# A gated recurrence, a convolution and an MLP on one core: the first gate product of a stretch, weight loads in the lead-in, masks by halves and one block of scores moved

## The chip, the cores and the metric

The kernel runs on one core of a Trainium2 chip. The time is the device time of one execution in microseconds (us), the median of three runs. The engines are TensorE (PE; its weight loads are PEld), VectorE (DVE), ScalarE (ACT), GpSimd (POOL) and SyncE (SP, which issues DMAs). Each has its own queue of instructions in program order, and they wait for each other by semaphores.

## What is computed

Four batches, eight heads, 768 tokens, head size 48, all float32. A recurrence per head, then a gated convolution MLP, then a layer norm MLP with a residual:

```python
state = alpha[:, :, t, :, None] * state + np.einsum('bhd,bhe->bhde', k[:, :, t], v[:, :, t])
y[:, :, t] = np.einsum('bhd,bhde->bhe', q[:, :, t], state)
...
h = np.maximum(x @ w_in, 0.0)                      # 384 -> 1024
gate = 1.0 / (1.0 + np.exp(-conv_out))             # conv over 3 tokens, per channel
x = h * gate @ w_out                               # 1024 -> 384
...
xn = (x - mu) / np.sqrt(var + 1e-06) * g_ln
return x + np.maximum(xn @ w_ch1, 0.0) @ w_ch2     # 384 -> 1536 -> 384
```

## The kernel before

Each float32 operand of the MLPs is split into a high part (fp32r) and a low rest, and a product is three products: high x high, low x high, high x low. The recurrence is done by chunks of 128 tokens, 24 in all (n = 0 to 23): the decays' running products ("a", DVE scans, then "inv", four reciprocals), the decayed queries and keys ("qk"), the scores on TensorE ("sc"), copied by ACT and masked by POOL in two halves (even heads, odd heads), the outputs ("out"), the turned keys ("kt"), the update of the state ("upd"), the new state and the split of the output into xt_hi and xt_lo ("x").

The MLPs run in eight **stretches** (g = 0 to 7, the loop `window(g)`) of 384 tokens. The first phase has tiles f = 0 to 7 of 128 hidden channels:

- `hid` f: nine products into a PSUM bank; ACT writes h (relu) and the middle tap into cv; DVE adds the two outer taps (L861, tap 0 and tap 2; the second depends on the first).
- `gate` f: ACT's sigmoid (L676), then on DVE the product h x cv (L868), the cast to g_hi (L872) and the rest g_lo (L874).
- `proj` f, up to three tiles later: nine products with w_out into three banks (bank5 to bank7), six with g_hi (L1072, L1073), three with g_lo (L1077).

After proj(7) follow `cx` (ACT copies the banks to x2_hi at L680, DVE makes x2_lo), then the second phase with z and proj2 tiles (f = 0 to 11) in the same manner, with w_ch1 and w_ch2 and relu in place of the gate. The order of all work is written out by hand: `window` lists the MLP tiles and, in `beside`, what of the recurrence stands behind which tile; every engine walks the same plan and does its share. In stretch 0 chunks 4, 5 and 6 are done, in stretch 1 chunks 7 to 9 and so on; stretch 7 has none left. So chunk 6, the seventh, has its scores behind proj2(6) of stretch 0.

Ahead of stretch 0 stands the **lead-in** with chunks 0 to 3. There the ACT queue also issues the weight loads ("stage", 384 KB each for w_out, w_ch1, w_ch2, in numbered pieces OUT, CH1, CH2), and ACT and POOL split the weights ("piece"). For w_ch1 TensorE first takes a piece's mean ("mean", L1139), which needs the load, and DVE centres it ("centre"). The masks are waited for at the head of the products from scores to outputs:

```python
pe.wait_ge(scores_masked, 2 * n + 2)
for p in range(NP):
    from_values(2 * p, Q, 3 * p + 1, not carried, False)
for p in range(NP):
    from_values(2 * p, 0, 3 * p, False, False)
    from_values(2 * p + 1, REST, 3 * p + 2, False, False)
```

Each such product fills a strip of 32 columns of the array, chosen by the third argument modulo 4.

## Time and profile before

| | |
|---|---|
| median of 3 runs (lowest to highest) | 634.61 us (634.34 to 636.75) |
| the profiled execution | 634.52 us, its span 632.8 us |
| PE busy | 617.7 us (98%) |
| DVE busy | 509.2 us (80%) |
| ACT busy | 248.1 us (39%) |
| POOL busy | 94.4 us (15%) |
| chain that ended last | PE 83%, DVE 8%, SPq 3%, DMA 2%, ACT 2%, issue 2% |
| granted TensorE clock | 1.0 in all of the span |

The span runs from the first to the last instruction; 1.7 us lie around it. Matmuls overlap in the profile (one takes some 0.34 us, the next starts about 0.17 us after it), so an idle time that a row names is shorter than the time lost: the step from start to start tells that. An entry in square brackets at a row's end is the engine's idle time before it and who ended it.

### The profile page before, as it was taken

To read this page: it belongs to the slowest core of one execution; us is meant where nothing else is said; L and a number is where in the kernel's file an instruction comes from. 1 tells how busy PE (TensorE), PEld (TensorE's weight loads), DVE (VectorE), ACT (ScalarE), POOL (GpSimd) and SP (SyncE) were. 2 spreads that over 40 slices of the span, in tenths; PEclk is the share of its full clock that TensorE was granted. 3 is DMA by queue.
4 is the path that set the end of the run, shared out by engine and by line. 5 is a ranking of instruction groups with operands and counts; after the bars stand their busy time and mean duration, and the time that the engine had idled before them with its cause. 6 is when DMAs were issued, how large, how long until landed. Compare 5 with 4: busy or idle time off the path is not lost.

```text
span 632.8 us, 12786 instructions
## 1 busy us (share of the span) xinstructions
PE 617.7 (98%) x5017; PEld 591.3 (93%) x5017; DVE 509.2 (80%) x908; ACT 248.1 (39%) x533; POOL 94.4 (15%) x159
## 2 busy tenths in 40 slices
PE   6999999999999999999999999999999999999998
PEld 5889998999999999999999999999999999999897
DVE  7989889899987999689997899779997898239422
ACT  2563533454134432444323642244324443245313
POOL 3660344300011000200002000010002000010001
PEclk9999999999999999999999999999999999999999
DMA  9962216431384124650274411841157400301031
GB/s 238 291 167 69 48 49 157 114 102 40 92 183 137 28 50 118 143 134 20 66 181 90 122 38 51 195 136 26 38 156 150 134 1 14 76 2 38 0 75 38
DMA packets 156709, 60.22 MB, mean 95 GB/s; under 512 B 117327, under 2 KB 152938, under 8 KB 156650
## 3 DMA queue, kind: packets, MB, share of 16 engines
q1 hardware_dynamic: 147168, 46.82, 31.9%
q10 hardware_dynamic: 9482, 12.60, 5.8%
q8 instruction: 39, 0.64, 0.4%
q14 instruction: 20, 0.16, 0.1%
HBM read 46.02 MB, written 13.37 MB: 94 GB/s over the span
## 4 chain that ended last, share of the span: by engine, by line
PE 83%; DVE 8%; SPq 3%; DMA 2%; ACT 2%; issue 2%; DVEq 0%
PE bank L1092 9%; PE bank L1093 8%; PE bank L1098 8%; PE bank L1121 7%; PE bank L1126 7%; PE bank L1122 7%; PE bank L1072 5%; PE bank L1077 4%; PE bank L1073 4%; PE bank L1047 4%; PE bank L1053 4%; PE bank L1048 4%; PE bank L967 3%; PE bank L996 3%; SPq L437 3%; DVE cv L861 3%
## 5 line engine op out<-in xcount | busy, mean ns | idle before, releaser
L688 ACT ACTIVATE g_hi<-bank 128x384 fp32r<-128x384 f32 x96 | 47.6, 496 | 164.7 <-PE bank L1098 164.7
L888 DVE SCALAR_TENSOR_TENSOR g_lo<-bank,g_hi 128x384 fp32r<-128x384 f32 x96 | 51.8, 540 | 66.2 <-ACT g_hi L688 65.7
L1092 PE MATMUL bank<-x_hi,w_ch_hi 128*128 128x384 f32 x288 | 99.7, 346 | 0.6 <-ACT x_hi L680 0.6
L1093 PE MATMUL bank<-x_hi,w_ch_lo 128*128 128x384 f32 x288 | 96.3, 335 | 0.0
L861 DVE SCALAR_TENSOR_TENSOR cv<-h,small_t,cv 128x384 f32<-128x384 f32 x128 | 78.8, 616 | 18.5 <-ACT cv L672 11.8
L1121 PE MATMUL bank<-w_ch_hi,g_hi 128*128 128x384 f32 x264 | 89.0, 337 | 0.0
L1122 PE MATMUL bank<-w_ch_lo,g_hi 128*128 128x384 f32 x264 | 88.2, 334 | 0.0
L595 POOL TENSOR_SCALAR_AFFINE_SELECT sc<-sc 128x512 f32<-128x512 f32 x48 | 30.3, 656 | 363.4 <-ACT sc L648 363.4
L817 DVE RECIPROCAL k_main<-decay 128x128 f32<-128x128 f32 x88 | 75.7, 913 | 2.3 <-issue 1.9
L1072 PE MATMUL bank<-g_hi,w_out_hi 128*128 128x384 f32 x192 | 67.0, 349 | 2.9 <-DVE g_hi L872 2.9
L1047 PE MATMUL bank<-xt_hi,w_in_hi 128*128 128x386 f32 x192 | 65.4, 341 | 0.1
L1098 PE MATMUL bank<-x_lo,w_ch_hi 128*128 128x384 f32 x288 | 65.4, 334 | 0.0
L1048 PE MATMUL bank<-xt_hi,w_in_lo 128*128 128x386 f32 x192 | 65.0, 339 | 0.0
L666 ACT ACTIVATE h<-bank 128x385 f32<-128x385 f32 x64 | 31.4, 490 | 85.2 <-PE bank L1053 85.2
L1073 PE MATMUL bank<-g_hi,w_out_lo 128*128 128x384 f32 x192 | 64.5, 336 | 0.0
L1126 PE MATMUL bank<-w_ch_hi,g_lo 128*128 128x384 f32 x264 | 60.0, 334 | 0.0
L1092 PEld LDWEIGHTS bank<-x_hi,w_ch_hi 128*128 128x128 f32 x288 | 54.0, 188 | 4.1 <-ACT x_hi L680 0.9
L1093 PEld LDWEIGHTS bank<-x_hi,w_ch_lo 128*128 128x128 f32 x288 | 54.1, 188 | 0.0
L1098 PEld LDWEIGHTS bank<-x_lo,w_ch_hi 128*128 128x128 f32 x288 | 51.3, 188 | 0.1
L1121 PEld LDWEIGHTS bank<-w_ch_hi,g_hi 128*128 128x128 f32 x264 | 49.5, 188 | 0.3
L1122 PEld LDWEIGHTS bank<-w_ch_lo,g_hi 128*128 128x128 f32 x264 | 49.6, 188 | 0.0
L1126 PEld LDWEIGHTS bank<-w_ch_hi,g_lo 128*128 128x128 f32 x264 | 47.0, 188 | 0.0
(123 smaller groups left out, 1136.3 us busy)
## 6 DMA issues: line engine op xcount, KB each, us to landing
a_in<-in_alpha_dram SPq DMA_DIRECT2D x74, 96.0 KB, 2.4
q_in<-in_q_dram SPq DMA_DIRECT2D x72, 96.0 KB, 2.4
k_in<-in_k_dram SPq DMA_DIRECT2D x72, 96.0 KB, 2.7
loaded<-in_moe_w_ch_dram ACTq DMA_DIRECT2D x12, 384.0 KB, 4.0
row_blocks<-scratch SPq DMA_DIRECT2D x8, 576.0 KB, 3.1
scratch<-row_blocks SPq DMA_DIRECT2D x32, 144.0 KB, 4.0
out_dram<-scratch ACTq DMA_DIRECT2D x24, 192.0 KB, 3.0
v_in<-in_v_dram SPq DMA_DIRECT2D x22, 192.0 KB, 3.2
```

Of the source, the lines that this page charges most:

```text
L817: nc.vector.reciprocal(k_hat(u)[:, cols], decay[u % 2][:, cols]).then_inc(inv_done, 1)
L861: nc.vector.scalar_tensor_tensor(out=cv[:, n % LAG, :], in0=h[:, tiles1(g, n) % NH, w + tap:w + tap + W], scalar=taps[:, tap, n:n + 1], in ...
L1047: pe.matmul(dst, hi[:, wcols], xt_hi[:, c, o:o + WH], start=c == 0, stop=False)
L1048: pe.matmul(dst, lo[:, wcols], xt_hi[:, c, o:o + WH], start=False, stop=False)
L1072: pe.matmul(ps_acc[c][:, 0:W], hi[:, wcols], g_hi[:, f % LAG, :], start=f == 0, stop=False)
L1073: pe.matmul(ps_acc[c][:, 0:W], lo[:, wcols], g_hi[:, f % LAG, :], start=False, stop=False)
L1092: pe.matmul(dst, hi[:, wcols], x2_hi[:, c, :], start=c == 0, stop=False)
L1093: pe.matmul(dst, lo[:, wcols], x2_hi[:, c, :], start=False, stop=False)
L1098: ins = pe.matmul(dst, hi[:, wcols], x2_lo[:, c, :], start=False, stop=c == CT - 1)
L1121: pe.matmul(ps_acc[j][:, 0:C], part, hi[:, wcols], start=f == 0, stop=False)
L1122: pe.matmul(ps_acc[j][:, 0:C], part, lo[:, wcols], start=False, stop=False)
L1126: ins = pe.matmul(ps_acc[j][:, 0:C], part, hi[:, wcols], start=False, stop=False)
```

## The change

Seven edits, in the order of the diff. In the lead-in the loads of four w_ch1 pieces go, one w_ch2 load moves a chunk later, and one w_ch1 load stands at the end, behind chunk 3's x. The loads taken out go behind `hid` tiles of stretch 0, and the w_ch2 loads there one to three tiles later. Two w_ch2 pieces are split behind z(9) and z(10) instead of z(7) and z(9). In stretch 0 the scores of chunk 6 stand behind proj2(7) instead of proj2(6), and the inverses of chunk 7 behind z(10) instead of z(9). In each stretch DVE does the product and the cast of tile 0 between the two outer taps of tile 1. The outputs of a chunk do all products of even heads but the last after the first mask, then wait for the second. In proj(7) the products of banks 5 and 6 come first, each counted by a new semaphore, for which ACT's x2_hi copies of these two banks wait; bank 7 comes last.

```diff
--- before.py
+++ after.py
@@ -83,26 +83,27 @@
         plan += several("piece", IN[2:5]) + several("stage", OUT[2:4]) + [("keep", 8)]
 
         plan += [("sc", 1), ("kt", 1)] + inverses(2, 0, 1, 2, 3) + [("qk", 2)]
-        plan += [("piece", IN[5]), ("piece", OUT[0])] + several("stage", CH1[1:3]) + [("stage", CH2[0])]
+        plan += [("piece", IN[5]), ("piece", OUT[0])]
         plan += [("a", 3), ("keep", 2), ("out", 1)] + inverses(3, 0, 1) + [("upd", 1), ("state", 1), ("x", 1)]
 
         plan += [("sc", 2), ("kt", 2), ("mean", CH1[0])] + inverses(3, 2, 3) + [("qk", 3), ("border", 0)]
-        plan += several("piece", OUT[1:3]) + several("stage", CH1[3:5])
+        plan += several("piece", OUT[1:3]) + [("stage", CH2[0])]
         plan += [("out", 2), ("upd", 2), ("centre", CH1[0]), ("state", 2), ("x", 2), ("ends", 3)]
 
         plan += [("sc", 3), ("kt", 3), ("a", 4), ("piece", OUT[3]), ("piece", CH2[0])]
-        plan += [("out", 3), ("upd", 3), ("x", 3), ("state", 3), ("ends", 4), ("piece", CH1[0])]
+        plan += [("out", 3), ("upd", 3), ("x", 3), ("state", 3), ("ends", 4), ("stage", CH1[1]), ("piece", CH1[0])]
         return plan
 
     def with_pieces(plan):
 
-        beside = {("hid", 0): several("stage", [CH1[5], CH2[1]]),
-                  ("hid", 1): [("stage", CH2[2])],
-                  ("hid", 2): [("mean", CH1[1]), ("stage", CH2[3])],
-                  ("hid", 3): [("centre", CH1[1]), ("mean", CH1[2]), ("stage", CH2[4])],
-                  ("hid", 4): [("centre", CH1[2]), ("mean", CH1[3]), ("stage", CH2[5])],
-                  ("hid", 5): [("centre", CH1[3]), ("mean", CH1[4])],
-                  ("hid", 6): [("centre", CH1[4]), ("mean", CH1[5])],
+        beside = {("hid", 0): several("stage", CH1[2:4]),
+                  ("hid", 1): [("stage", CH1[4])],
+                  ("hid", 2): [("mean", CH1[1]), ("stage", CH1[5])],
+                  ("hid", 3): [("centre", CH1[1]), ("mean", CH1[2]), ("stage", CH2[1])],
+                  ("hid", 4): [("centre", CH1[2]), ("mean", CH1[3]), ("stage", CH2[2])],
+                  ("hid", 5): [("centre", CH1[3]), ("mean", CH1[4]), ("stage", CH2[3])],
+                  ("hid", 6): [("centre", CH1[4]), ("mean", CH1[5]), ("stage", CH2[4])],
+                  ("hid", 7): [("stage", CH2[5])],
                   ("gate", 7): [("centre", CH1[5])],
                   ("cx", CT - 1): [("piece", CH1[1]), ("piece", CH1[2]), ("piece", CH2[1])],
                   ("z", 1): [("piece", CH1[3])],
@@ -110,8 +111,8 @@
                   ("z", 4): [("piece", CH1[4])],
                   ("z", 5): [("piece", CH2[3])],
                   ("z", 6): [("piece", CH1[5])],
-                  ("z", 7): [("piece", CH2[4])],
-                  ("z", 9): [("piece", CH2[5])]}
+                  ("z", 9): [("piece", CH2[4])],
+                  ("z", 10): [("piece", CH2[5])]}
         made = []
         for item in plan:
             made.append(item)
@@ -180,8 +181,8 @@
                       ("proj2", 4): [("out", Bc), ("upd", Bc), ("state", Bc), ("x", Bc)],
                       ("z", 7): [("qk", Cc), ("kt", Cc)],
                       ("z", 8): [("a", An)],
-                      ("proj2", 6): [("sc", Cc)],
-                      ("z", 9): inverses(An),
+                      ("proj2", 7): [("sc", Cc)],
+                      ("z", 10): inverses(An),
                       ("proj2", 9): [("out", Cc), ("upd", Cc), ("state", Cc), ("x", Cc)],
                       ("z", 11): [("qk", An)]}
         plan = []
@@ -361,6 +362,7 @@
         ghi_done = sem("ghi_done")
         glo_done = sem("glo_done")
         acc1_done = sem("acc1_done")
+        x2_ready = sem("x2_ready")
 
         x2hi_done = sem("x2hi_done")
         x2lo_done = sem("x2lo_done")
@@ -676,7 +678,10 @@
                         nc.scalar.activation(cv[:, n % LAG, :], cv[:, n % LAG, :], ACT.Sigmoid).then_inc(gate_done, 1)
                     elif what == "cx":
 
-                        act.wait_ge(acc1_done, tiles1(g, FT1))
+                        if n < CT - 1:
+                            act.wait_ge(x2_ready, g * (CT - 1) + n + 1)
+                        else:
+                            act.wait_ge(acc1_done, tiles1(g, FT1))
                         nc.scalar.activation(x2_hi[:, n, :], ps_acc[n][:, 0:W], ACT.Copy).then_inc(x2hi_done, 1)
                     elif what == "yt":
 
@@ -741,6 +746,26 @@
 
             def by_blocks(into):
                 return into[:, :].rearrange("c (p i m) -> c p m i", p=NP, m=M)
+
+            def outer_tap(g, n, i):
+
+                w, tap = g % NW, 2 * i
+                dve.wait_ge(tap1_done, tiles1(g, n + 1))
+                if i:
+                    dve.wait_ge(taps_done, 2 * tiles1(g, n) + 1)
+                nc.vector.scalar_tensor_tensor(out=cv[:, n % LAG, :], in0=h[:, tiles1(g, n) % NH, w + tap:w + tap + W],
+                                               scalar=taps[:, tap, n:n + 1], in1=cv[:, n % LAG, :],
+                                               op0=ALU.mult, op1=ALU.add).then_inc(taps_done, 1)
+
+            def gate_high(g, n):
+
+                w = g % NW
+                dve.wait_ge(gate_done, tiles1(g, n + 1))
+                nc.vector.tensor_tensor(cv[:, n % LAG, :], h[:, tiles1(g, n) % NH, 1 + w:1 + w + W], cv[:, n % LAG, :], ALU.mult).then_inc(g_done, 1)
+                dve.wait_ge(g_done, tiles1(g, n + 1))
+                if n >= LAG:
+                    dve.wait_ge(acc1_done, tiles1(g, n - LAG + 1))
+                nc.vector.tensor_copy(g_hi[:, n % LAG, :], cv[:, n % LAG, :]).then_inc(ghi_done, 1)
 
             def new_state(n):
 
@@ -853,23 +878,13 @@
                                                 xt_hi[:, :, o:o + P].bitcast(F32), ALU.subtract).then_inc(xlo_done, 1)
                     elif what == "hid":
 
-                        w = g % NW
-                        for i, tap in ((0, 0), (1, 2)):
-                            dve.wait_ge(tap1_done, tiles1(g, n + 1))
-                            if i:
-                                dve.wait_ge(taps_done, 2 * tiles1(g, n) + 1)
-                            nc.vector.scalar_tensor_tensor(out=cv[:, n % LAG, :], in0=h[:, tiles1(g, n) % NH, w + tap:w + tap + W],
-                                                           scalar=taps[:, tap, n:n + 1], in1=cv[:, n % LAG, :],
-                                                           op0=ALU.mult, op1=ALU.add).then_inc(taps_done, 1)
+                        outer_tap(g, n, 0)
+                        if n == 1:
+                            gate_high(g, 0)
+                        outer_tap(g, n, 1)
                     elif what == "gate":
-
-                        w = g % NW
-                        dve.wait_ge(gate_done, tiles1(g, n + 1))
-                        nc.vector.tensor_tensor(cv[:, n % LAG, :], h[:, tiles1(g, n) % NH, 1 + w:1 + w + W], cv[:, n % LAG, :], ALU.mult).then_inc(g_done, 1)
-                        dve.wait_ge(g_done, tiles1(g, n + 1))
-                        if n >= LAG:
-                            dve.wait_ge(acc1_done, tiles1(g, n - LAG + 1))
-                        nc.vector.tensor_copy(g_hi[:, n % LAG, :], cv[:, n % LAG, :]).then_inc(ghi_done, 1)
+                        if n > 0:
+                            gate_high(g, n)
                         dve.wait_ge(ghi_done, tiles1(g, n + 1))
                         nc.vector.tensor_tensor(g_lo[:, n % LAG, :], cv[:, n % LAG, :], g_hi[:, n % LAG, :].bitcast(F32),
                                                 ALU.subtract).then_inc(glo_done, 1)
@@ -1005,11 +1020,13 @@
                         held = state[:, p, :, :].rearrange("p i e -> p (i e)")[:, e:e + Q]
                         pe.matmul(place(quarter), held, q_hat[n % 2][:, p * P:(p + 1) * P], start=quarter < NQ, stop=False,
                                   skip_group_check=True)
-                pe.wait_ge(scores_masked, 2 * n + 2)
+                pe.wait_ge(scores_masked, 2 * n + 1)
                 for p in range(NP):
                     from_values(2 * p, Q, 3 * p + 1, not carried, False)
                 for p in range(NP):
                     from_values(2 * p, 0, 3 * p, False, False)
+                pe.wait_ge(scores_masked, 2 * n + 2)
+                for p in range(NP):
                     from_values(2 * p + 1, REST, 3 * p + 2, False, False)
                 for p in range(NP):
                     ins = from_values(2 * p + 1, -REST, 3 * p + 1, False, True)
@@ -1067,14 +1084,29 @@
                         pe.wait_ge(state_done, updates_before(AHEAD + 1))
                     if f % 2 == 0:
                         split_wait(pe, number["w_out", f, f * C])
-                for c in range(CT):
+                def from_high(c):
                     wcols = slice(f * C + c * P, f * C + (c + 1) * P)
                     pe.matmul(ps_acc[c][:, 0:W], hi[:, wcols], g_hi[:, f % LAG, :], start=f == 0, stop=False)
                     pe.matmul(ps_acc[c][:, 0:W], lo[:, wcols], g_hi[:, f % LAG, :], start=False, stop=False)
-                pe.wait_ge(glo_done, tiles1(g, f + 1))
-                for c in range(CT):
+
+                def from_low(c):
                     wcols = slice(f * C + c * P, f * C + (c + 1) * P)
-                    ins = pe.matmul(ps_acc[c][:, 0:W], hi[:, wcols], g_lo[:, f % LAG, :], start=False, stop=f == FT1 - 1)
+                    return pe.matmul(ps_acc[c][:, 0:W], hi[:, wcols], g_lo[:, f % LAG, :], start=False, stop=f == FT1 - 1)
+
+                if f < FT1 - 1:
+                    for c in range(CT):
+                        from_high(c)
+                    pe.wait_ge(glo_done, tiles1(g, f + 1))
+                    for c in range(CT):
+                        ins = from_low(c)
+                else:
+                    for c in range(CT - 1):
+                        from_high(c)
+                    pe.wait_ge(glo_done, tiles1(g, f + 1))
+                    for c in range(CT - 1):
+                        from_low(c).then_inc(x2_ready, 1)
+                    from_high(CT - 1)
+                    ins = from_low(CT - 1)
                 ins.then_inc(acc1_done, 1)
 
             def z(g, f):
```

ACT, lead-in, from chunk 1's keys to chunk 2's scores and loads (w_in, w_out and w_ch are weights, xt the first MLP's input), before:

```order
L631 ACTIVATE w_in_hi<-loaded 128x512
L631 ACTIVATE w_out_hi<-loaded 128x768
L619 DMA loaded<-in_moe_w_ch_dram 128x3x256 x2
L619 DMA loaded<-in_moe_w_ch_dram 128x2x384
L656 ACTIVATE xt_hi<-bank 128x3x128
L648 ACTIVATE sc<-bank 128x512 x2
L652 ACTIVATE k_row<-bank 128x512
L631 ACTIVATE w_out_hi<-loaded 128x768 x2
L619 DMA loaded<-in_moe_w_ch_dram 128x3x256 x2
L656 ACTIVATE xt_hi<-bank 128x3x128
```

and now:

```order
L633 ACTIVATE w_in_hi<-loaded 128x512
L633 ACTIVATE w_out_hi<-loaded 128x768
L658 ACTIVATE xt_hi<-bank 128x3x128
L650 ACTIVATE sc<-bank 128x512 x2
L654 ACTIVATE k_row<-bank 128x512
L633 ACTIVATE w_out_hi<-loaded 128x768 x2
L621 DMA loaded<-in_moe_w_ch_dram 128x2x384
L658 ACTIVATE xt_hi<-bank 128x3x128
L650 ACTIVATE sc<-bank 128x512 x2
```

Of the five loads one is left here, of w_ch2, and it stands where two of w_ch1 stood.

DVE, the start of stretch 1 (the taps of tiles 0 and 1, the gate of tile 0, the first tap of tile 2), before:

```order

```

and now:

```order

```

Product and cast moved up by one tap; the rest g_lo stands where it stood.

TensorE, the end of the first phase of stretch 0 (proj(7)), before:

```order
L1072 MATMUL bank5<-g_hi,w_out_hi 128x384 [waits ghi_done]
L1073 MATMUL bank5<-g_hi,w_out_lo 128x384
L1072 MATMUL bank6<-g_hi,w_out_hi 128x384
L1073 MATMUL bank6<-g_hi,w_out_lo 128x384
L1072 MATMUL bank7<-g_hi,w_out_hi 128x384
L1073 MATMUL bank7<-g_hi,w_out_lo 128x384
L1077 MATMUL bank5<-g_lo,w_out_hi 128x384 [waits glo_done]
L1077 MATMUL bank6<-g_lo,w_out_hi 128x384
L1077 MATMUL bank7<-g_lo,w_out_hi 128x384
L950 MATMUL bank1<-ident,q_in 128x128 [waits xlo_done,centred,state_done,q_loaded0,k_loaded0]
```

and now:

```order
L1089 MATMUL bank5<-g_hi,w_out_hi 128x384 [waits ghi_done]
L1090 MATMUL bank5<-g_hi,w_out_lo 128x384
L1089 MATMUL bank6<-g_hi,w_out_hi 128x384
L1090 MATMUL bank6<-g_hi,w_out_lo 128x384
L1094 MATMUL bank5<-g_lo,w_out_hi 128x384 [waits glo_done]
L1094 MATMUL bank6<-g_lo,w_out_hi 128x384
L1089 MATMUL bank7<-g_hi,w_out_hi 128x384
L1090 MATMUL bank7<-g_hi,w_out_lo 128x384
L1094 MATMUL bank7<-g_lo,w_out_hi 128x384
L965 MATMUL bank1<-ident,q_in 128x128 [waits xlo_done,centred,state_done,q_loaded0,k_loaded0]
```

The three products of bank 7 moved behind the g_lo products of banks 5 and 6.

## Rows read from the trace of the kernel before

**Rows 1.** The page, part 1: busy us, share of the span, instructions

```profile
PE 617.7 (98%) x5017; PEld 591.3 (93%) x5017; DVE 509.2 (80%) x908; ACT 248.1 (39%) x533; POOL 94.4 (15%) x159
```

**Rows 2.** Timeline, TensorE, stretch 7, hid(3) to proj(0): start, us, engine, line, what

```profile
570.14 0.69 PE L1053 MATMUL bank<-xt_lo,w_in_hi 128*128 128x386 f32 x3
571.11 0.44 PE L1072 MATMUL bank<-g_hi,w_out_hi 128*128 128x384 f32 x1 [0.27 <-DVE g_hi L872]
571.38 0.34 PE L1073 MATMUL bank<-g_hi,w_out_lo 128*128 128x384 f32 x1
```

**Rows 3.** Timeline, ScalarE and VectorE, stretch 7, around its first gate product

```profile
568.72 0.51 ACT L676 ACTIVATE cv<-cv 128x384 f32<-128x384 f32 x1
...
568.84 1.34 DVE L861 SCALAR_TENSOR_TENSOR cv<-h,small_t,cv 128x384 f32<-128x384 f32 x2 [0.26 <-ACT cv L672]
...
570.10 0.55 DVE L868 TENSOR_TENSOR cv<-h,cv 128x384 f32<-128x384 f32 x1
...
570.69 0.36 DVE L872 CAST g_hi<-cv 128x384 fp32r<-128x384 f32 x1
...
571.56 1.34 DVE L861 SCALAR_TENSOR_TENSOR cv<-h,small_t,cv 128x384 f32<-128x384 f32 x2
```

**Rows 4.** Timeline, VectorE and TensorE's weight loads, stretch 6, before proj(7)

```profile
518.87 0.36 DVE L872 CAST g_hi<-cv 128x384 fp32r<-128x384 f32 x1
...
519.48 0.19 PEld L1072 LDWEIGHTS bank<-g_hi,w_out_hi 128*128 128x128 f32 x1
```

**Rows 5.** Timeline, TensorE and ScalarE, stretch 7, proj(7) to z(0)

```profile
589.50 0.44 PE L1072 MATMUL bank<-g_hi,w_out_hi 128*128 128x384 f32 x1 [0.60 <-DVE g_hi L872]
...
590.68 0.69 PE L1077 MATMUL bank<-g_lo,w_out_hi 128*128 128x384 f32 x3
...
591.40 0.87 ACT L680 ACTIVATE x_hi<-bank 128x384 fp32r<-128x384 f32 x2 [2.94 <-PE bank L1077]
...
591.94 0.44 PE L1092 MATMUL bank<-x_hi,w_ch_hi 128*128 128x384 f32 x1 [0.58 <-ACT x_hi L680]
```

**Rows 6.** Timeline, TensorE, stretch 0, the scores of chunk 6

```profile
107.51 1.16 PE L967 MATMUL bank<-q_hat,k_main 64*128 64x128 f32 x16 [1.08 <-DVE k_main L839]
```

**Rows 7.** Timeline, GpSimd and VectorE, stretch 0, scans and a subtraction

```profile
93.66 1.83 POOL L588 TENSOR_TENSOR w_ch_lo<-loaded,w_ch_hi 128x768 fp32r<-128x768 f32 x1 [2.17 <-ACT w_ch_hi L631]
...
94.49 3.01 DVE L792 TENSOR_TENSOR_SCAN decay<-decay,ident 128x128 f32<-128x128 f32 x4
...
109.69 1.94 DVE L792 TENSOR_TENSOR_SCAN decay<-decay,ident 128x128 f32<-128x128 f32 x4
```

**Rows 8.** Chain, timeline and DMA issues, lead-in, the outputs of chunk 3

```profile
29.79 6.64 DMA scratch<-in_v_dram
...
34.45 1.08 ACT L648 ACTIVATE sc<-bank 128x512 f32<-128x512 f32 x2 [1.16 <-PE bank L967]
...
35.12 1.26 POOL L595 TENSOR_SCALAR_AFFINE_SELECT sc<-sc 128x512 f32<-128x512 f32 x2 [0.78 <-ACT sc L648]
...
36.47 0.86 PE L1006 MATMUL bank<-q_hat,state 128*32 128x128 f32 x24 [1.03 <-DMA scratch<-in_v_dram]
37.15 1.06 PE L996 MATMUL bank<-sc,scratch 128*32 128x128 f32 x32
...
36.63 0.85 ACT L631 ACTIVATE w_ch_hi<-loaded 128x768 fp32r<-128x768 f32 x1
38.28 0.49 ACT L656 ACTIVATE xt_hi<-bank 128x384 fp32r<-128x384 f32 x1 [0.79 <-PE bank L996]
...
loaded<-in_moe_w_ch_dram ACTq DMA_DIRECT2D x12, 384.0 KB, 4.0
```

**Rows 9.** Timeline, TensorE and ScalarE, stretch 0: a mean, the first sigmoid, proj(7)

```profile
43.76 1.46 PE L1139 MATMUL bank<-loaded,shares 128*128 128x256 f32 x6
...
44.83 0.53 ACT L676 ACTIVATE cv<-cv 128x384 f32<-128x384 f32 x1
...
69.64 0.44 PE L1072 MATMUL bank<-g_hi,w_out_hi 128*128 128x384 f32 x1 [0.36 <-DVE g_hi L872]
```

## The prediction

> **What bounds the kernel now.** I read the page first: TensorE is busy 617.7 of 632.8 us [rows 1], so only two things can shorten the run: less matmul work, or fewer gaps between matmuls. The change removes no matmul. I therefore went through TensorE's timeline for places where one matmul starts later than its usual step after the one before, and looked at who released it. A product of 384 columns starts 0.17 to 0.18 us after the one before (three cover 0.69, one alone 0.34) [rows 2, 5]. The gaps of more than 0.3 us behind the lead-in are few: the first projection of stretches 1 to 7 (waits for DVE's g_hi), the last projection of stretches 0 and 7 (the same), z(0) of stretch 7 (waits for ACT's x2_hi) and the scores of chunk 6 (wait for DVE's keys). In the lead-in the last one is chunk 3's outputs, which wait for values from DMA. Each part of the change aims at one of these. The profiled execution took 634.52 us (span 632.8), the median of three is 634.61; I sum from 634.52 and treat the 0.09 between them as nothing.
>
> **First gate product between the taps.** In stretch 7 the last hid(3) matmuls start at 570.14, 570.32 and 570.50, so proj(0) was due at 570.68; it starts at 571.11, and its second matmul 0.27 later instead of 0.175, because the weight load had not been done ahead [rows 2]. That is 0.43 + 0.10 = 0.53 us. The release is g_hi(0), whose cast ends at 571.05 [rows 3].
> After the change DVE runs tap 0 of tile 1, product and cast of tile 0, tap 2 of tile 1, g_lo(0). Two taps take 1.34 together, so one takes 0.62 with a gap of some 0.05 for the dependence; the product begins 0.08 before the second tap's end (570.10 against 570.18) because it depends on other data; the cast begins 0.04 after the product it needs [rows 3]. So neighbours that depend on each other cost about 0.12 more than neighbours that don't. Now: tap 568.84 to 569.46, product from 569.37 (its sigmoid ended at 568.72 + 0.51 = 569.23, in time by 0.14), cast 569.96 to 570.32, second tap to 570.86, g_lo(0) to 571.33. g_hi(0) is there 0.19 before its weight load is wanted (570.51), and g_lo(0) before 570.51 + 6 x 0.174 = 571.55. The stall goes whole. Two dependent pairs became independent, and the taps of tile 2 start at 571.25 instead of 571.56: DVE itself gains 0.31.
> **What is late next** is the end of the same phase, since DVE works without a break from there to gate(7). In stretch 6 the cast of g_hi(7) ends at 518.87 + 0.36 = 519.23 and the weight load that needs it starts at 519.48 [rows 4]: 0.25 spare, of which the handover takes 0.05. TensorE comes 0.53 earlier, DVE 0.31: 0.20 - 0.22 = -0.02. So 0.50 of 0.53 stays; this is the tightest of stretches 1 to 6, and I take it for all: 6 x 0.50 = 3.0 us. Were DVE to gain nothing, 0.20 would stay.
> In stretch 7 nothing is spare: proj(7) already waits (0.60 idle) at 589.50 [rows 5]. There only DVE's own 0.31 counts.
>
> **x2_hi a half projection early.** At the end of stretch 7 the last g_lo product starts at 590.68 + 0.35 = 591.03, ACT starts x2_hi(0) 0.37 later (591.40) and z(0) starts when it ends, at 591.94, against 591.20 without a wait [rows 5]; with the late weight load that is 0.84. After the change bank 5 is complete with the fifth matmul of proj(7), so x2_hi(0) starts 0.71 earlier relative to the end of the projection, and the wait shrinks to some 0.14: 0.70 saved. In stretches 1 to 6 the outputs and updates of a chunk stand between proj(7) and z(0) and in stretch 0 eight transposes, so there it is nothing. g_lo(7) is wanted after four products instead of six, so 0.35 earlier behind g_hi(7): its weight load would start 0.63 after g_hi(7)'s, and g_lo(7) is ready 0.6 after it (a subtraction of 0.55 and the handover). It just fits. Stretch 7 in all: 0.31 + 0.70 = 1.0 us.
> The change puts an increment on two more matmuls per projection. A projection of ch2 with one on every third matmul keeps the same step in this trace. The Trainium skill (TensorE: Matmul & The Clock Gate, "The cost: per-tile semaphore tail") has increments serialise at about 26 ns each; sixteen more would by it be an estimated 0.4 us, and the forecast 629.6.
>
> **Chunk 6's scores a tile on.** They start at 107.51 after 1.08 us idle, released by DVE's k_main [rows 6]; by the steps of the products before them they are 1.25 late. Every score block starts 0.10 late after a projection anyway, so 1.15 of the 1.25 is to be had. Now z(9) and proj2(7) (18 x 0.173 = 3.1 us) come first, which is more than enough. The price: the inverses of chunk 7 (they wait for these scores) go behind g_lo(10), and the last two w_ch2 pieces are split later, on ACT and POOL. One of them then lies over chunk 7's scans on DVE. Such scans take 1.94 alone (109.69), but 3.01 when they start inside a POOL subtraction (93.66 to 95.49) [rows 7]: they sit until it ends, then run their 2.0. The skill says so too (SBUF — State Buffer, "Who interferes with whom"): a DVE instruction with two SBUF inputs and a GpSimd one that reads SBUF exclude each other whole. By the rows: z(9) now ends at 106.36 + 1.56 = 107.9, its relu and the weight copy (0.85) end at 109.3, the subtraction (1.83) at 111.2, the scans 2.0 later at 113.2, g_lo(9) at 113.9. z(11) would start at 106.36 + 4 x 1.56 + 1.1 for the scores = 113.7. I charge 0.2. Net 0.95.
>
> **w_ch1 loads out of the lead-in, half masks.** Chunk 3's values are issued at 29.79 and land after 6.64 us; TensorE waits 1.03 for them and starts at 36.47 [rows 8]. Five weight pieces of 384 KB each stand on ACT's DMA queue in the 8 us before that (three with chunk 1's work, two with chunk 2's); one stays. With 1.5 MB less ahead of and beside the values, they should land well over 1 us earlier. What is late then: both score copies end at 34.45 + 1.08 = 35.53, so outputs start at 35.58, 0.89 earlier; the second mask ends at 35.12 + 1.26 = 36.38, and the state part takes 0.68 (36.47 to 37.15), so all-mask waiting would cost 0.17 here and the new order nothing; ACT is in a weight copy until 36.63 + 0.85 = 37.48, where xt_hi(3) took place at 38.28 [rows 8]. The last of these decides: 0.80 us. Everywhere else the masks are done before TensorE asks, so the half masks give nothing.
> Against this stands stretch 0. Its first sigmoid follows a table load and ends at 44.83 + 0.53 = 45.36 [rows 9], now 0.80 earlier, 44.56. DVE has tap 0 of tile 1 done before that, waits for the sigmoid, and only then does product, cast, second tap, g_lo: 44.60 + 1.46 + 0.41 = 46.47 to the next taps, where before it was 45.38 + 1.46 = 46.84 (1.46 is the way from product to next taps in [rows 3], 570.10 to 571.56; 0.41 is a tap of 0.62 less 0.08 for overlap and 0.13 for the pair that no longer depends). DVE gains 0.37 where TensorE gained 0.80, so it is 0.4 late, and proj(7) of stretch 0 already waits for it (0.36 idle at 69.64) [rows 9]. Net of lead-in and stretch 0: 0.4 us.
>
> **Sum**: 3.0 + 1.0 + 0.95 + 0.4 = 5.35; 634.52 - 5.35 = 629.2 us.
>
> **Rivals.**
> A: DVE gets no time of its own from the new order. Stretches 1 to 6 keep 0.20, stretch 7 nothing of the first product: 1.8 + 0.31 less, so 631.3. For it: nothing. Against it: the 0.08 overlap and 0.04 gap in [rows 3]. 0.08.
> B: the loads come too late in their new place. The mean of the second w_ch1 piece is taken at 43.76, 0.80 earlier after the change; its load is issued behind xt_hi(3), about 37.5. At the median of 4.0 us it lands at 41.5 in time; at the 6.64 that the values needed, at 44.1, and TensorE stands 1.2 us [rows 8, 9]. That gives 630.4. Little else is in the queues by then. 0.10.
> C: the values land no earlier, since SP's own queue holds them up. 0.4 less, 629.6, or 0.8 with stretch 0 as computed, 630.0. 0.10.
> D, slower: the outputs lose their pairing. Sixteen output products run as eight steps of two (the 32 rows of one group take 1.06) [rows 8]. The new order changes which column strips are neighbours for eight of them. If a pair had to run one after the other, four steps of 0.11 would be added per chunk, 24 x 0.44 = 10.6 us: 639.8. It beats the gain from 0.22 us, two steps, per chunk on. Against it: in the old order a strip already comes back after two products without a longer step. 0.04.
> The change doing what it says, on this sum: 0.68.
>
> **Range and chances.** Best case: stretch 0 loses nothing and z(11) does not wait, 628.6, with some tenths for the uneven slack of stretches 1 to 6: 628.2. At the other end A, B and C reach 631.3; leaving out the outer part of A, 631.0. One measurement of this kernel tells about 0.5%, 3.2 us, from nothing: faster means under 631.4. A, B and C each stay under it, two together don't: faster 0.91, same 0.05, slower 0.04.
>
> **What would show it.** Right: proj(0) of every stretch starts one step after hid(3); proj(7) of stretch 7 starts 0.3 earlier relative to its first tap; its z(0) waits 0.1 to 0.2; chunk 6's scores start without an idle entry; chunk 3's outputs start 0.9 earlier and wait for scores' copies; proj(7) of stretch 0 waits about 0.4 longer. Wrong: TensorE waiting at the means of stretch 0 (B), longer steps inside the outputs (D), or stretches 2, 4 and 6 waiting at proj(7) by 0.3 (A).

## The result, and the profile after

The changed kernel takes 629.18 us (median of 4 runs, 628.61 to 629.54) against 634.52 us (4 runs, 634.34 to 636.75): a ratio of 0.9907, 95% interval 0.9883 to 0.9931. The forecast was 629.2. The profiled execution took 629.54 us, its span is 627.8 us. TensorE has the same work as in [rows 1]:

```profile
PE 617.8 (98%) x5017; PEld 593.8 (95%) x5017; DVE 509.2 (81%) x908; ACT 248.4 (40%) x533; POOL 94.1 (15%) x159
```

The start of marked TensorE instructions in both traces shows where the 5.0 us of the span went. The last column is what each part gained over the mark above it:

| TensorE's first product of | before | after | gained |
|---|---|---|---|
| chunk 1's outputs | 24.88 | 25.08 | -0.20 |
| hid(0), stretch 0 | 38.91 | 38.29 | 0.82 |
| proj(7), stretch 0 | 69.64 | 69.79 | -0.77 |
| hid(0), stretch 1 | 123.06 | 122.12 | 1.09 |
| hid(0), stretch 7 | 564.26 | 560.31 | 3.01 |
| z(0), stretch 7 | 591.94 | 586.96 | 1.03 |
| end of the span | 632.79 | 627.81 | 0.00 |

TensorE's timeline in stretch 7, the last hid(3) products and proj(0) (start, us, engine, line, what), where [rows 2] has the wait:

```profile
566.20 0.70 PE L1070 MATMUL bank<-xt_lo,w_in_hi 128*128 128x386 f32 x3
566.73 0.33 PE L1089 MATMUL bank<-g_hi,w_out_hi 128*128 128x384 f32 x1
566.90 0.33 PE L1090 MATMUL bank<-g_hi,w_out_lo 128*128 128x384 f32 x1
```

VectorE's timeline at the same place answers to [rows 3]:

```profile
564.90 0.62 DVE L756 SCALAR_TENSOR_TENSOR cv<-h,small_t,cv 128x384 f32<-128x384 f32 x1 [0.27 <-ACT cv L674]
565.43 0.55 DVE L764 TENSOR_TENSOR cv<-h,cv 128x384 f32<-128x384 f32 x1
566.02 0.36 DVE L768 CAST g_hi<-cv 128x384 fp32r<-128x384 f32 x1
566.30 0.61 DVE L756 SCALAR_TENSOR_TENSOR cv<-h,small_t,cv 128x384 f32<-128x384 f32 x1
566.83 0.55 DVE L889 TENSOR_TENSOR g_lo<-cv,g_hi 128x384 fp32r<-128x384 f32 x1
567.29 0.61 DVE L756 SCALAR_TENSOR_TENSOR cv<-h,small_t,cv 128x384 f32<-128x384 f32 x1
```

VectorE has this order in every stretch: tap 0 of tile 1, product and cast of tile 0, tap 2 of tile 1, g_lo of tile 0; before, both taps stood ahead of the product. proj(0) follows hid(3) after one step. From the first tap of tile 1 to the first tap of tile 2 VectorE now needs 2.39 us (564.90 to 567.29), before 2.72 (568.84 to 571.56 in [rows 3]): 0.33 of its own. Only the cast starts after its neighbour's end (0.04); taps, product and g_lo start 0.08 to 0.09 before it.

TensorE at the end of the first phase of stretch 7, against [rows 5]:

```profile
585.24 0.44 PE L1089 MATMUL bank<-g_hi,w_out_hi 128*128 128x384 f32 x1 [0.84 <-DVE g_hi L768]
585.52 0.34 PE L1090 MATMUL bank<-g_hi,w_out_lo 128*128 128x384 f32 x1
585.70 0.34 PE L1089 MATMUL bank<-g_hi,w_out_hi 128*128 128x384 f32 x1
585.87 0.34 PE L1090 MATMUL bank<-g_hi,w_out_lo 128*128 128x384 f32 x1
586.04 0.51 PE L1094 MATMUL bank<-g_lo,w_out_hi 128*128 128x384 f32 x2
...
586.74 0.34 PE L1094 MATMUL bank<-g_lo,w_out_hi 128*128 128x384 f32 x1
586.96 0.44 PE L1124 MATMUL bank<-x_hi,w_ch_hi 128*128 128x384 f32 x1
587.24 0.34 PE L1125 MATMUL bank<-x_hi,w_ch_lo 128*128 128x384 f32 x1
```

z(0) carries no idle entry: it starts 0.22 after the last product of proj(7), where a step is 0.17. Its wait for x2_hi is gone and 1.72 us instead of 2.44 lie between proj(7) and z(0). The wait at proj(7) has grown from 0.60 to 0.84: TensorE came 0.53 earlier and VectorE 0.33.

The scores of chunk 6 (TensorE's timeline, stretch 0), then the subtraction and the scans of chunk 7 beside them on GpSimd and on VectorE, against [rows 6, 7]:

```profile
108.89 0.69 PE L1158 MATMUL bank<-w_ch_hi,g_lo 128*128 128x384 f32 x3
109.51 1.16 PE L982 MATMUL bank<-q_hat,k_main 64*128 64x128 f32 x16
```

```profile
109.36 1.81 POOL L590 TENSOR_TENSOR w_ch_lo<-loaded,w_ch_hi 128x768 fp32r<-128x768 f32 x1 [9.41 <-ACT w_ch_hi L633]
```

```profile
109.69 3.48 DVE L817 TENSOR_TENSOR_SCAN decay<-decay,ident 128x128 f32<-128x128 f32 x4
113.21 0.17 DVE L741 TENSOR_TENSOR ends<-decay,own 128x8 f32<-128x8 f32 x1
113.30 1.01 DVE L903 SCALAR_TENSOR_TENSOR g_lo<-bank,g_hi 128x384 fp32r<-128x384 f32 x2
```

The scores do not wait. The price came as forecast: the four scans take 3.48 us instead of 1.94, because a subtraction of GpSimd ends at 111.17 and they run their 2.0 us behind it; they end at 113.17 (forecast 113.2). At z(11) TensorE loses 0.18 us to what stands behind them: the step into it is 0.24 and the next 0.28, before both were 0.17.

The lead-in, chunk 3: ScalarE's, GpSimd's and TensorE's timelines, against [rows 8]:

```profile
34.66 1.08 ACT L650 ACTIVATE sc<-bank 128x512 f32<-128x512 f32 x2 [1.16 <-PE bank L982]
```

```profile
35.33 1.26 POOL L597 TENSOR_SCALAR_AFFINE_SELECT sc<-sc 128x512 f32<-128x512 f32 x2 [0.79 <-ACT sc L650]
```

```profile
35.84 0.86 PE L1021 MATMUL bank<-q_hat,state 128*32 128x128 f32 x24 [0.19 <-issue]
36.49 1.08 PE L1011 MATMUL bank<-sc,scratch 128*32 128x128 f32 x32
```

The wait for the values is gone (1.03 in [rows 8]). The outputs start 0.10 after the score copies' end (35.74), where the forecast had 0.05, and the values' products begin at 36.49, 0.10 before the last mask ends (36.59), which only the order by even heads allows.

Stretch 0 is the one place that lost time. ScalarE after h(0), VectorE, and TensorE at proj(7), against [rows 9]:

```profile
40.15 0.49 ACT L668 ACTIVATE h<-bank 128x385 f32<-128x385 f32 x1 [1.23 <-PE bank L1070]
40.68 0.62 ACT L674 ACTIVATE cv<-h,small_t 128x384 f32<-128x384 f32 x1
40.69 1.48 ACTq L621 DMA_DIRECT2D loaded<-in_moe_w_ch_dram  x2
42.27 0.49 ACT L668 ACTIVATE h<-bank 128x385 f32<-128x385 f32 x1 [0.97 <-PE bank L1070]
...
43.43 1.28 ACT L678 ACT_TABLE_LOAD   x1
44.72 0.52 ACT L678 ACTIVATE cv<-cv 128x384 f32<-128x384 f32 x1
```

```profile
41.01 1.80 DVE L741 TENSOR_TENSOR ends<-decay,own 128x8 f32<-128x8 f32 x1
42.73 1.85 DVE L756 SCALAR_TENSOR_TENSOR cv<-h,small_t,cv 128x384 f32<-128x384 f32 x3
45.28 0.56 DVE L764 TENSOR_TENSOR cv<-h,cv 128x384 f32<-128x384 f32 x1 [0.69 <-ACT cv L678]
```

```profile
69.79 0.44 PE L1089 MATMUL bank<-g_hi,w_out_hi 128*128 128x384 f32 x1 [1.14 <-DVE g_hi L768]
```

hid(0) starts 0.62 earlier than before, but the sigmoid of tile 0 only 0.11 (44.72 against 44.83). Two DMA issues on ScalarE's queue take 1.48 us here and hold h(1), which comes 3.98 us after hid(0) and not 3.46. In the trace of before the same place reads:

```profile
41.31 0.92 ACTq L619 DMA_DIRECT2D loaded<-in_moe_w_ch_dram  x2
42.37 0.49 ACT L666 ACTIVATE h<-bank 128x385 f32<-128x385 f32 x1 [0.45 <-PE bank L1053]
```

A second row in stretch 0 came later against hid(0): GpSimd's subtraction, behind which VectorE's work is held. Before:

```profile
40.43 2.16 POOL L583 TENSOR_TENSOR w_ch_lo<-loaded,w_ch_hi 128x768 fp32r<-128x768 f32 x1
```

```profile
42.54 2.58 DVE L861 SCALAR_TENSOR_TENSOR cv<-h,small_t,cv 128x384 f32<-128x384 f32 x4
```

It ends 3.68 us after hid(0) there, and the first tap starts at 3.63. In the changed kernel it ends at 42.78 (its row stands in the last section), 4.49 after hid(0), and the first tap (42.73) starts at 4.44. TensorE came earlier and GpSimd's row did not.

### The profile page after: what moved, and what is told of

The parts are those of the page before. It is cut to its first block, busy times and chain, and to the rows that moved or that the text cites. A ratio compares the mean times of both kernels' runs of the same rounds, so it can differ in the third digit from the quotient of the medians.

```text
span 627.8 us, 12786 instructions
## 1 busy us (share of the span) xinstructions
PE 617.8 (98%) x5017; PEld 593.8 (95%) x5017; DVE 509.2 (81%) x908; ACT 248.4 (40%) x533; POOL 94.1 (15%) x159
## 4 chain that ended last, share of the span: by engine, by line
PE 86%; DVE 9%; issue 2%; ACT 2%; DMA 1%; SPq 0%; ACTq 0%; DVEq 0%
PE bank L1124 9%; PE bank L1125 8%; PE bank L1130 8%; PE bank L1153 7%; PE bank L1158 7%; PE bank L1154 7%; PE bank L982 4%; PE bank L1089 4%; PE bank L1064 4%; PE bank L1070 4%; PE bank L1065 4%; PE bank L1094 4%; PE bank L1090 4%; PE bank L1011 3%; DVE cv L756 3%; PE bank L1021 3%
## 5 line engine op out<-in xcount | busy, mean ns | idle before, releaser
L678 ACT ACTIVATE cv<-cv 128x384 f32<-128x384 f32 x64 | 33.1, 517 | 36.0 <-DVE cv L756 35.8
```

## Experiments

The theory: four waits of TensorE go, each worth what the forecast's sum says, and stretch 0 gives some of it back. The rivals are those of the prediction. In what follows **the way** is the time on TensorE from the first product of hid(0) to the first of proj(7) in stretch 0: 30.73 us before, 31.50 after. It leaves out the lead-in, whose length varies between executions. First each part alone on the kernel before. The edits below are shown in part, and "..." marks what is left out.

**The new order of tile 0's product and cast alone.**

```diff
...
+                        outer_tap(g, n, 0)
+                        if n == 1:
+                            gate_high(g, 0)
+                        outer_tap(g, n, 1)
                     elif what == "gate":
...
+                        if n > 0:
+                            gate_high(g, n)
```

> The kernel before with one edit: DVE's product and cast of tile 0 between the outer taps of tile 1, in all eight stretches. Theory (the parts add up): stretches 1 to 6 give 0.50 each, stretch 7 only 0.31 (its proj(7) still waits for g_hi(7)), and stretch 0 loses 0.35, because its first sigmoid stands behind the table load and the second tap of tile 1 now waits for it: -3.0 - 0.3 + 0.35 = -2.95, 631.5 us. In the trace the first tap of tile 2 follows the first tap of tile 1 by 2.4 instead of 2.7 us. Rival (DVE gains no time, only the order changes): that distance stays 2.7, stretches 1 to 6 give 0.2 each, 633.2 us.

Measured: 631.12 us (6 runs), ratio 0.9945 (0.9927 to 0.9962). Stretches 1 to 6 are 2.99 us shorter, stretch 7 is 0.34. The way is 0.26 longer, but little of that is the order's: hid(0) came 0.44 earlier in this execution, GpSimd's subtraction ends 4.41 us after it, and three kernels with the old order in which it ends 4.35 to 4.42 after have a way of 30.89 to 30.95 already. Rival A (VectorE gains nothing of its own) falls: stretch 7 could gain only by VectorE's own time.

**x2_hi early alone** (the half of the diff with x2_ready, from_high and from_low).

> The kernel before with one edit: proj(7) does banks 5 and 6 first, and ACT's x2_hi copies of them wait for their own count. Theory: only stretch 7 gains, 0.70 us, since elsewhere other work stands between proj(7) and z(0): 633.8 us; in the trace z(0) of stretch 7 starts within 0.2 of its step instead of 0.74 late, and the step after a counted product is 0.174. Rival (increments on matmuls queue up): the gain is less by 0.4 and the steps after counted products are longer.

Measured: 633.72 us (10 runs), ratio 0.9981 (0.9966 to 0.9996). Between proj(7) and z(0) of stretch 7 0.70 us go. Another 0.13 go in stretch 0, where the forecast had nothing: z(2) starts 6.31 us after proj(7) and not 6.47, since ScalarE is through its copies earlier. The way is 0.07 longer, and from stretch 1 to stretch 7 nothing moves. TensorE's timeline of this kernel there:

```profile
589.33 0.45 PE L1076 MATMUL bank<-g_hi,w_out_hi 128*128 128x384 f32 x1 [0.62 <-DVE g_hi L876]
...
590.85 0.34 PE L1081 MATMUL bank<-g_lo,w_out_hi 128*128 128x384 f32 x1
591.07 0.44 PE L1111 MATMUL bank<-x_hi,w_ch_hi 128*128 128x384 f32 x1
```

**Loads out of the lead-in alone** (the `stage` lines of the diff).

> The kernel before with one edit: the weight loads moved as in the change (out of the lead-in, behind the hid tiles); splits, scores and gates as before. Theory: chunk 3's outputs start about 0.9 earlier and the first hid about 0.7, but DVE in stretch 0 can't follow (its first taps wait for a GpSimd subtraction that doesn't move), so that proj(7) of stretch 0 starts only 0.2 to 0.4 earlier: 634.2 us. Rival 1: all of the 0.7 is kept, 633.8. Rival 2 (the values are held by SP's own queue): the outputs of chunk 3 start as before, 634.5 or later.

Measured: 634.06 us (12 runs), ratio 0.9991 (0.9978 to 1.0004). From chunk 1's outputs to hid(0) it is 0.72 us shorter, the way is 0.22 longer: 0.50 stays, where 0.2 to 0.4 was expected. The median alone could not tell this from nothing; the trace can.

**Half masks alone**, one execution.

```diff
-                pe.wait_ge(scores_masked, 2 * n + 2)
+                pe.wait_ge(scores_masked, 2 * n + 1)
...
+                pe.wait_ge(scores_masked, 2 * n + 2)
+                for p in range(NP):
```

> The kernel before with one edit: outputs of even heads behind the first mask, of odd heads behind the second. Theory: nothing, since the masks are done before TensorE asks for them in every chunk of the kernel before (chunk 3's outputs wait for values, which come after the masks): 634.5 us, and from chunk 3's outputs to the first hid 2.44 us as before. Rival (a wait in the middle of the products costs a step): 24 chunks with 0.05 to 0.1 more each, 635.7 to 637 us.

Measured: 634.49 us; every mark from the start of chunk 3's outputs on is 0.02 to 0.06 earlier than before, so nothing. Beside the loads they are worth some 0.1: from chunk 3's outputs to hid(0) the kernel with loads alone needs 2.55 us, the changed one 2.45, the one before 2.44. Two other kernels with whole masks need 2.55 too, in executions in which the values came in time: the second mask is waited for only where the values are not.

**Chunk 6's scores a tile on alone.**

```diff
-                       ("proj2", 6): [("sc", Cc)],
-                       ("z", 9): inverses(An),
+                       ("proj2", 7): [("sc", Cc)],
+                       ("z", 10): inverses(An),
```

> The kernel before with one edit: chunk 6's scores behind proj2(7), chunk 7's inverses behind z(10), and the last two w_ch2 pieces split behind z(9) and z(10). Theory: -1.15 for the wait, +0.1 at z(11) because a GpSimd subtraction holds chunk 7's scans (3.5 instead of 1.9 us): 633.4 us. Rival (DVE becomes late at stretch 1): the first tap of stretch 1 starts later than ACT's middle tap allows, and less than 0.6 stays.

Measured: 633.63 us (12 runs), ratio 0.9984 (0.9972 to 0.9996). From proj(7) of stretch 0 to stretch 1 it is 0.96 us shorter. In the changed kernel the same part is 1.09 shorter; the other 0.13 is what x2_hi early gives there.

**Does an increment on a matmul cost time?** The kernel before, with an increment of an otherwise unused semaphore on two more of the products of each hid, proj and z tile, 448 in all.

```diff
+                    if c < CT - 1:
+                        ins.then_inc(extra_done, 1)
...
```

> The kernel before with an increment of a semaphore that nobody waits for on two more matmuls of each hid, proj and z tile (the low products that had none): 448 more increments on TensorE. Theory (as a projection of ch2 with one on every third matmul shows): nothing, 634.5 us, and every step stays 0.173 to 0.178. Rival (increments queue up at an estimated 26 ns each, by the Trainium skill's page TensorE: Matmul & The Clock Gate, The cost: per-tile semaphore tail): 11 us more if none of it is hidden, 646 us.

Measured: 634.53 us (10 runs) against 634.64, ratio 0.9999 (0.9988 to 1.0009); all parts from stretch 1 to the end keep their length to 0.02. The Trainium skill (TensorE: Matmul & The Clock Gate, "The cost: per-tile semaphore tail") has the increments of products packed by tiles serialise, with about 26 ns for each in the tail, which for 448 would be an estimated 11.6 us. With products of 384 columns one behind another this trace shows none of it, so the measurement decides.

**Rival D: does a strip that comes back at once double its step?** The kernel before, with the values' products of the middle of each chunk ordered so that every pair of neighbours falls on one strip.

```diff
-                for p in range(NP):
-                    from_values(2 * p, 0, 3 * p, False, False)
-                    from_values(2 * p + 1, REST, 3 * p + 2, False, False)
+                for p, odd in ((0, 0), (2, 1), (0, 1), (2, 0), (1, 0), (3, 1), (1, 1), (3, 0)):
...
```

> The kernel before with the middle eight products of each chunk's outputs in another order: the same strip of 32 columns twice in a row, four times per chunk. Theory (the step of 0.11 per two products is set by something else than the strips, since the order of before has a strip back after two products at no cost): nothing, 634.5 us. Rival (products of one strip run one after the other): up to 0.44 us per chunk, 10.6 us in all, 645 us; in the trace longer steps inside the products from scores to outputs.

Measured: 635.57 us (10 runs), ratio 1.0011 (1.0000 to 1.0022). A group of 32 such rows in stretch 5 takes 1.09 us, before 1.06:

```profile
469.86 1.09 PE L996 MATMUL bank<-sc,v_in 128*32 128x128 f32 x32
```

The marks of stretches 1 to 6 drift by 0.76 us over 17 chunks, 0.04 each, a tenth of the 0.44 that rival D had per chunk. D falls for the changed order, and its price with it.

**Stretch 0: the table load.** The changed kernel, with a sigmoid of a 3-column tile ahead of the lead-in, so that ScalarE loads its table at 7.84 us of the span and not in stretch 0.

```diff
+            act.wait_ge(s_const, CONSTS)
+            nc.scalar.activation(rstd[:, :], half[:, :], ACT.Sigmoid)
```

> The changed kernel with one sigmoid of three columns put on ACT ahead of the lead-in's first copy, so that the table with sigmoid is loaded there in place of the first one, and no load stands ahead of the first gate of stretch 0. Theory: in the changed kernel the way from the first hid to proj(7) of stretch 0 is 31.50 us against 30.73 before, because DVE waits for the sigmoid behind the table load (product of tile 0 at 45.28, 0.69 idle). Without the load the product follows the first tap of tile 1 at once, DVE is 0.75 earlier and the way is 30.75: 628.4 us. Rival (ACT's DMA issues between the hid tiles hold the sigmoid, not the table): the way stays above 31.2.

Measured: 629.01 us (5 runs), ratio 0.9909 (0.9892 to 0.9925). The way is 30.87, 0.63 below the changed kernel's. So ScalarE's row (h(1), table load, sigmoid) is what the gate product of the changed kernel's stretch 0 waits for. Without the load the product follows the tap ahead of it, whose row starts behind GpSimd's subtraction, and the way is still some 0.15 longer than before. The median shows it by 0.2 only, within what the lead-in varies.

**Stretch 0: the DMA issues.**

```diff
-        beside = {("hid", 0): several("stage", CH1[2:4]),
-                  ("hid", 1): [("stage", CH1[4])],
+        beside = {("hid", 0): [("stage", CH1[2])],
+                  ("hid", 1): several("stage", CH1[3:5]),
```

> The changed kernel, with the load of the fourth w_ch1 piece staged behind hid 1 instead of hid 0, so that one transfer instead of two is issued from ScalarE's queue ahead of h(1) in stretch 0. Theory (the issue that took 1.07 us on ScalarE's queue is what holds h(1), the sigmoid of tile 0 and with it the gate product): the way from the first hid product to proj(7) of stretch 0 falls from 31.50 to about 31.0 us. Rival (the half masks or the order of GpSimd and VectorE set it): 31.4 to 31.5 us. The time of the one look is not read below 1 us, since the lead-in's length varies from one execution to the next.

Measured: 628.60 us, the way 31.27: 0.23 shorter, about half of what was expected. ScalarE's timeline of this kernel:

```profile
40.04 0.37 ACTq L621 DMA_DIRECT2D loaded<-in_moe_w_ch_dram  x1
41.10 0.49 ACT L668 ACTIVATE h<-bank 128x385 f32<-128x385 f32 x1 [0.45 <-PE bank L1070]
41.62 0.62 ACT L674 ACTIVATE cv<-h,small_t 128x384 f32<-128x384 f32 x1
41.63 0.92 ACTq L621 DMA_DIRECT2D loaded<-in_moe_w_ch_dram  x2
42.58 1.28 ACT L678 ACT_TABLE_LOAD   x1 [0.33 <-issue]
```

h(1) comes 0.53 earlier against hid(0), at 3.45 us as before, so the two issues are what held it. But the two issues now stand ahead of the table load and hold that for 0.33.

**Stretch 0: the order.**

```diff
-                        if n == 1:
+                        if n == 1 and g > 0:
                             gate_high(g, 0)
...
-                        if n > 0:
+                        if n > 0 or g == 0:
                             gate_high(g, n)
```

> The changed kernel, with the old order (gate product and cast of tile 0 ahead of all taps of tile 1) in stretch 0 only. Theory (in stretch 0 the gate product waits 0.69 us for ScalarE wherever it stands, so the new place gains nothing there, and the old one lets the taps of tile 2 begin about as early): way from the first hid product to proj(7) 31.3 to 31.6 us. Rival (the new place costs stretch 0 some 0.3 to 0.4 us, since it puts the wait for ScalarE's gate between two taps; the kernel that made only that part had 30.99 there against 30.73): 31.1 us.

Measured: 628.93 us, the way 31.03: 0.47 shorter, so the rival holds. VectorE's timeline of this kernel beside the one of the changed kernel above tells why:

```profile
42.63 2.58 DVE L756 SCALAR_TENSOR_TENSOR cv<-h,small_t,cv 128x384 f32<-128x384 f32 x4
45.13 0.55 DVE L764 TENSOR_TENSOR cv<-h,cv 128x384 f32<-128x384 f32 x1
45.72 0.36 DVE L768 CAST g_hi<-cv 128x384 fp32r<-128x384 f32 x1
46.11 0.56 DVE L889 TENSOR_TENSOR g_lo<-cv,g_hi 128x384 fp32r<-128x384 f32 x1
46.59 1.33 DVE L756 SCALAR_TENSOR_TENSOR cv<-h,small_t,cv 128x384 f32<-128x384 f32 x2
```

All four taps run while ScalarE loads its table, and nothing is idle. In the new order the product waits 0.69 us with the fourth tap queued behind it.

**The new order for tiles 0 to 5, in every stretch.**

```diff
-                        if n == 1:
-                            gate_high(g, 0)
+                        if 1 <= n <= FT1 - 2:
+                            gate_high(g, n - 1)
...
-                        if n > 0:
+                        if n >= FT1 - 2:
                             gate_high(g, n)
```

> The changed kernel, with the gate product and cast of tiles 0 to 5 each put between the taps of the next tile, in every stretch (the changed kernel does it for tile 0 alone). Theory (each such place takes the dependent gap out of VectorE's row once, as the first one did with 0.33 us): VectorE finishes a stretch up to 1.6 us earlier; that is paid out only where proj(7) waits: about 0.9 us in stretch 7 (its wait of 1.00 us falls to about 0.1), 0.1 us in each of stretches 2, 4 and 6, and 1.2 us in stretch 0 (wait of 1.31 us). In all 629.2 - 2.4 = 626.8 us. Rival (the gain of the first place came from the wait for the first tile's gate alone, and the other tiles have no gap to give): 629.2 us, all waits at proj(7) as they were. Second rival (later casts come too late for their own products): waits at proj(1) to proj(6) appear, and the time rises to 630 or more.

Measured: 628.50 us (5 runs, 626.70 to 629.67), ratio 0.9892 (0.9872 to 0.9911). From hid(0) of stretch 0 to the end the profiled execution needs 587.52 us, the changed kernel 589.52, the one before 593.88. So 2.0 us go, of 2.4 expected: 1.1 in stretch 0 (the way is 30.39), 0.4 in stretches 1 to 6, 0.5 in stretch 7. VectorE in stretch 7 of this kernel, tile 6's first tap and the product of tile 7:

```profile
578.32 0.62 DVE L756 SCALAR_TENSOR_TENSOR cv<-h,small_t,cv 128x384 f32<-128x384 f32 x1 [0.73 <-ACT cv L674]
...
584.31 0.56 DVE L764 TENSOR_TENSOR cv<-h,cv 128x384 f32<-128x384 f32 x1 [0.59 <-ACT cv L678]
```

VectorE has caught up with TensorE: it waits 0.73 for hid(6)'s tap from ScalarE, so what it gained before is no longer passed on, and proj(7) still waits (0.28 idle, 0.45 by the steps, against 1.00). The rows put the rest to the chain hid, h, taps, sigmoid, product, cast of tiles 6 and 7; no run shortens that chain.
This profiled execution had a slow lead-in: TensorE stands idle 1.25 us ahead of 23.55, and waits 1.56 for a transfer of alpha at 26.18, where the changed kernel's has 0.29 for ScalarE (24.08).

**The same with the table ahead of the lead-in.**

> The kernel of split_all, with ScalarE's sigmoid table loaded once before the lead-in by a sigmoid of a 3-column tile, so that stretch 0 has no table load of its own. Theory: both act on the same wait, that of proj(7) of stretch 0 (1.31 us); each alone takes away 0.6 to 1.2 us of it, so the two together gain little beyond the better one: 626.7 us. Rival (in stretch 0 ScalarE's row is what is late, and VectorE's order does nothing there): split_all leaves the wait of stretch 0, and this kernel is 0.6 us or more below split_all.

Measured: 627.49 us (5 runs, 626.76 to 628.39), ratio 0.9877 (0.9859 to 0.9894), the lowest median of all. From hid(0) to the end 587.49 us, the same as without the table edit: as expected both act on one wait, and the rival falls. The median's 1.0 us between the two comes from ahead of hid(0), or from chance; neither was looked into further. Against the changed kernel the gain is 2.03 us by the traces and 1.69 by the medians, whose intervals overlap.

## Why the prediction was right, and where it was not

**First gate product, 3.0 us in stretches 1 to 6:** 3.01 measured (3.00 alone). The mechanism held, but the slack did not come out as charged, 0.50 in each: stretches 1, 3 and 5 gave 0.53 to 0.56, all of their stall, and 2, 4 and 6 gave 0.43 to 0.46, since proj(7) there now starts 0.30 to 0.34 after the product ahead of it and not 0.20. That the sum is 3.0 comes from the two kinds evening out. The 0.10 to 0.14 of each late proj(7) are also all that the new order for the other tiles could give there, and gave (0.4).

**Stretch 7, 1.0 us:** 1.03, as 0.33 (forecast 0.31) and 0.70. The overlap of independent neighbours read from [rows 3] was enough to price it.

**Chunk 6, 0.95 us:** 0.96 alone. The end of the delayed scans was right to 0.03 us, and the 0.2 charged for z(11) came as 0.18. The 1.09 of the table holds 0.13 that x2_hi early gives in stretch 0, a gain that the forecast put at nothing.

**Lead-in, 0.80 us:** 0.82 from chunk 1's outputs on. Rival C (values land no earlier) and B (the mean waits) did not happen. The mechanism holds in all traces: in the seven kernels with the loads moved TensorE waits for no values behind chunk 1, and hid(0) follows chunk 1's outputs by 13.20 to 13.35 us. The size is that of this pair. The kernel before needed 14.03 there, five other kernels with the old loads 13.75 to 13.95, and the sixth 15.41: each waited for values, at chunk 2's outputs, at chunk 3's or at both. Against the five the gain is 0.4 to 0.75, so 0.82 for 0.80 is in part luck too. The 0.20 at chunk 1's outputs is what is left of a start that was 1.17 later at chunk 1's scores (21.17 against 20.00), ahead of all that the change touches; its cause stays open.

**Stretch 0, a loss of 0.4 us, is the mis-sized term:** it measured 0.77. The step that failed is that the first sigmoid comes "now 0.80 earlier, 44.56". It ended at 45.24 and not 44.56, 6.95 us after hid(0) where it was 6.45 before. The forecast moved ScalarE's row as a whole with hid(0) and did not count that the two DMA issues in it could take longer than the 0.92 us they took before; they took 1.48. The gate product therefore waited 0.69 us, with a tap behind it. With the new order, that lateness passes on whole (us after hid(0)):

| kernel with the new order | sigmoid of tile 0 ends | its product starts | the way |
|---|---|---|---|
| table ahead of the lead-in | 6.34 | 6.37 | 30.87 |
| new order alone | 6.44 | 6.47 | 30.99 |
| one issue later | 6.75 | 6.78 | 31.27 |
| changed kernel | 6.95 | 6.99 | 31.50 |

From the product to proj(7) it is 24.5 us in each. So 0.26 of the 0.77 are there with the sigmoid in time, where the forecast had 0.4, and 0.51 are the late sigmoid, which the forecast had not. Undone one at a time on the changed kernel, the order in stretch 0 gives 0.47 back, the issue 0.23, the table load 0.63; these overlap, since all three shorten one wait.

The 0.26 in turn is for the most part GpSimd's, which the forecast left out. With VectorE's order as it was, in kernels made from the one before, the way is 30.71 to 30.80 where GpSimd's subtraction ends 2.5 to 4.3 us after hid(0) (four traces), and 30.89 to 30.95 where it ends 4.35 to 4.42 after (three, the increments, the paired strips and the loads alone), as VectorE's taps start behind it. No run moves that subtraction, so this part is read from the traces and not shown by an edit. Why the issues took longer stays open too: the kernel with the loads alone has the same two issues at the same place, and there they took 0.93.

The sum was 5.35 and the profiled executions differ by 4.98: lead-in and stretch 0 gave -0.15 (the 0.20 of the late start within it) where 0.4 was forecast, the rest 5.13 against 4.95 (the 0.13 of x2_hi within it). The other 0.36 lie between the profiled execution of the changed kernel (629.54) and its median (629.18), so that the median met the forecast to the tenth is in part luck.

## What to carry to other kernels

On an in-order engine a product between two dependent taps takes the gap out of the row, 0.33 us for the two pairs that it parts here, but it also queues the second tap behind whatever the product waits for: in stretch 0 each tenth of a microsecond that the sigmoid was late lengthened the way by as much. So use such an order where its input is surely there, and keep independent work ahead of it where it is late. A saved wait is paid out up to the slack of the next wait on the same engine (here 0.43 to 0.56 of 0.53 to 0.56, and 0.33 where there was no slack); read that slack in each stretch before summing. When a wait early in a kernel goes, ask which engines come earlier with it and which do not: GpSimd's row did not. A DMA issue on a compute engine's queue is work of that engine: price it with a range, and look at who stands behind it.

## What the runs showed that was not expected

- Two DMA issues of 384 KB behind each other on ScalarE's queue, between h(0) and h(1) of stretch 0, took 0.91 to 0.93 us in eight traces and 1.2 to 1.48 in five, a single one 0.37. In the changed kernel they held the next activation by 0.5 us. The five are the changed kernel and the four made from it that keep two issues there.
- On VectorE a product of 128x8 takes 0.17 us alone (113.21) and 1.80 us where it starts inside a GpSimd subtraction (41.01): it is held until that ends, as the scans are. GpSimd's row in the changed kernel:

```profile
40.63 2.15 POOL L585 TENSOR_TENSOR w_ch_lo<-loaded,w_ch_hi 128x768 fp32r<-128x768 f32 x1
```

  The Trainium skill states this exclusion for a VectorE instruction with two SBUF inputs and a GpSimd one that reads SBUF (SBUF — State Buffer, "Who interferes with whom"), and the trace agrees, now with 3.48 against 1.94 us for four scans.
- The lead-in's length varies with the execution: chunk 1's outputs start between 24.06 and 27.21 us in these traces, though the work ahead of them is nearly the same. From chunk 1's outputs to hid(0) kernels with the old loads differ by up to 1.66 us, and the way by 0.24. From stretch 1 on, parts of equal code repeat to some 0.05 us. So edits of a few tenths were read from marks in the trace, and the medians only confirm their sum.
